# Weight slots of the first token pair made one group sooner, products placed between dependent sums, one block product moved

**Profiler page.** One profiled execution on the slowest core, in us unless ns is written; L12 is line 12 of the kernel. 1 busy time (PEld: TensorE's weight loads), 2 busy tenths in 40 slices (PEclk: granted clock), 3 DMA queues, 4 the chain that ended last, 5 costly groups with the idle time before them and its releaser, 6 DMA issues.

```text
span 1095.2 us, 13878 instructions
## 1 busy us (share of the span) xinstructions
PE 1083.5 (99%) x4888; PEld 901.3 (82%) x4888; DVE 820.9 (75%) x1251; ACT 577.9 (53%) x995; POOL 147.1 (13%) x166
## 2 busy tenths in 40 slices
PE   9999999999999999999999999999999999999998
PEld 8978777778887888887888887888888788898897
DVE  6898888886678776667887667877667877766876
ACT  8887655545554445454444455444555444545443
POOL 6341214410001110001110000110000111000000
PEclk9999999999999999999999999999999999999999
DMA  8724632454233334233333423332422333432430
GB/s 319 277 90 156 241 120 94 166 202 140 101 106 135 135 104 137 101 125 115 113 123 101 139 101 121 120 135 102 139 101 102 135 135 108 143 104 89 151 119 34
DMA packets 30437, 144.55 MB, mean 132 GB/s; under 512 B 3232, under 2 KB 4256, under 8 KB 30368
## 3 DMA queue, kind: packets, MB, share of 16 engines
q1 hardware_dynamic: 30368, 143.67, 37.9%
HBM read 119.14 MB, written 24.51 MB: 131 GB/s over the span
## 4 chain that ended last, share of the span: by engine, by line
PE 88%; DVE 5%; ACT 4%; issue 2%; DMA 0%; POOL 0%; DVEq 0%; SPq 0%; ACTq 0%; POOLq 0%
PE ps L1119 29%; PE ps L1123 28%; PE ps L1120 28%; PE ps L1147 2%; DVE u L872 1%; DVE ring L942 1%; ACT gp L597 1%; ACT blocks L603 1%; DVE u L866 1%; DVE blocks L878 1%; ACT ring L659 1%; PE ps L1143 0%; DVE second L919 0%; PE ps L1144 0%; PE ps L1142 0%
## 5 line engine op out<-in xcount | busy, mean ns | idle before, releaser
L1119 PE MATMUL ps<-yx,ring 128*128 128x512 f32 (+1 forms) x504 | 198.4, 394 | 4.9 <-DVE ring L942 2.4
L1123 PE MATMUL ps<-yx,ring 128*128 128x512 f32 (+1 forms) x504 | 194.6, 386 | 0.7 <-DVE yx L857 0.7
L1120 PE MATMUL ps<-yx,ring 128*128 128x512 f32 (+1 forms) x504 | 194.3, 386 | 0.0
L907 DVE TENSOR_TENSOR gp<-blocks,gp 128x512 fp32r<-128x512 f32 (+1 forms) x192 | 130.4, 680 | 73.9 <-ACT blocks L603 72.5
L621 ACT ACTIVATE gp<-second 128x512 fp32r<-128x512 f32 (+1 forms) x144 | 89.1, 623 | 134.4 <-DVE second L919 132.1
L597 ACT ACTIVATE gp<-blocks 128x512 fp32r<-128x512 f32 (+1 forms) x144 | 89.1, 619 | 131.7 <-DVE blocks L878 114.9
L1123 PE MATMUL ps<-gp,wo_hi 128*128 128x512 f32 (+1 forms) x384 | 148.0, 385 | 0.6 <-DVE gp L907 0.6
L1120 PE MATMUL ps<-gp,wo_lo 128*128 128x512 f32 (+1 forms) x384 | 147.9, 385 | 0.0
L1119 PE MATMUL ps<-gp,wo_hi 128*128 128x512 f32 (+1 forms) x384 | 147.9, 385 | 0.0
L866 DVE TENSOR_TENSOR u<-ps,s 128x512 f32<-128x512 f32 (+1 forms) x120 | 81.4, 678 | 87.0 <-PE ps L1123 73.1
L1119 PE MATMUL ps<-vx,ring 128*128 128x512 f32 (+1 forms) x336 | 130.7, 389 | 0.2 <-ACT blocks L603 0.2
(11 more groups left out here) (130 smaller groups left out, 1734.2 us busy)
## 6 DMA issues: line engine op xcount, KB each, us to landing
ring<-weight_slots SPq DMA_DIRECT2D x100, 896.0 KB, 4.5
weight_slots<-ring SPq DMA_DIRECT2D x20, 896.0 KB, 5.0
kq<-in_kq_dram SPq DMA_DIRECT2D x23, 512.0 KB, 5.1
v_raw<-in_v_dram SPq DMA_DIRECT2D x10, 512.0 KB, 4.8
out_dram<-second SPq DMA_DIRECT2D x5, 1024.0 KB, 8.8
piece<-in_w_out_dram SPq DMA_DIRECT2D x14, 256.0 KB, 3.3
w_in_raw<-in_w_in_dram SPq DMA_DIRECT2D x2, 1024.0 KB, 11.3
raw_gate<-in_w_gv_dram SPq DMA_DIRECT2D x6, 256.0 KB, 6.0
```

The lines of the kernel that those rows point to most:

```text
L907: nc.vector.tensor_tensor(g_block(group, b, 1), block_tile(group, b), g_block(group, b, 0).bitcast(F32), ALU.subtract).then_inc(g_split, 1)
L1119: nc.tensor.matmul(acc, w_h, x_h, start=start, stop=False, skip_group_check=more)
L1120: nc.tensor.matmul(acc, w_l, x_h, start=False, stop=False, skip_group_check=more)
L1123: return nc.tensor.matmul(acc, w_h, x_l, start=False, stop=stop, skip_group_check=more)
```

**Old kernel.**

| | before |
|---|---|
| median of 3 runs | 1097.62 us (1097.15 to 1098.2) |
| profiled execution, its time | 1096.97 us |
| profiled execution, its span | 1095.2 us |
| TensorE matmul busy | 1083.5 us (99%) |
| VectorE busy | 820.9 us (75%) |
| ScalarE busy | 577.9 us (53%) |
| GpSimd busy | 147.1 us (13%) |
| granted TensorE clock | 1.00 |

**Reference program.**

```python
# channel attention: q, k, v are [6016, 256]
qn = q / (norm(q, axis=0) + 1e-6); kn = k / (norm(k, axis=0) + 1e-6)
a = softmax(kn.T @ qn / tau)          # [256, 256]
x = v @ a
# block 1: w_in [256, 2048], w_out [2048, 256]
h = x @ w_in
y = maximum(0.01 * h, h) @ w_out
# block 2: w_gate, w_val [256, 1536], w_out2 [1536, 256]
out = (sigmoid(y @ w_gate) * (y @ w_val)) @ w_out2
```

**Patch.** In the first pair the slots of gate and value group 1 are both made behind the last h group, where before the one was made inside that group and the other in the middle of the y chain. The slot of gate group j + 1 is made during gate group j instead of during value group j, and GpSimd forms its sums one group sooner. The load of the sigmoid table moves behind the second y split. In all pairs the product of block 2 of a value group moves from the end of that group to between the sums u2 and u3 of the next gate group; in the last group of the last pair c22 stands ahead of the first product; and in every pair y_block(5, 2) moves from behind group_first of h group 7 to ahead of it.

```diff
--- before.py
+++ after.py
@@ -477,9 +477,9 @@
 
                 if n >= HG + 4:
                     if kind == "gate":
+                        pool.wait_ge(p_done, 4 * (k - 2) + 1)
+                    else:
                         pool.wait_ge(p_split, 4 * (k - 1))
-                    else:
-                        pool.wait_ge(p_done, 4 * (k - 1) + 2)
                 elif k > 2 or kind != "h":
                     pool.wait_ge(product_mm, 7 * min(X[group] - 3, HG - 1) + 2)
                 nc.gpsimd.tensor_tensor(s_1, a21, a22, ALU.add).then_inc(slot_step, 1)
@@ -502,8 +502,10 @@
                                 v_sums_(p + 1, n)
                             else:
                                 v_lo(p + 1, n - 4)
-                        if p == 0 and 1 < j + 1 < GG:
-                            slot_sums_((kind, 0, j + 1))
+                        if p == 0 and kind == "gate" and 1 < j + 1 < GG:
+                            slot_sums_(("value", 0, j + 1))
+                        if p == 0 and kind == "value" and j + 2 < GG:
+                            slot_sums_(("gate", 0, j + 2))
 
         @block.scalar
         def _(act):
@@ -698,8 +700,8 @@
             W_copy(5)
             slot_hi_(("h", 0, 1))
             g_evict(("h", 0, 0), 0)
+            g_evict(("h", 0, 0), 1)
             W_copy(6)
-            g_evict(("h", 0, 0), 1)
             g_evict(("h", 0, 0), 2)
             s1_copy(("h", 0, 1))
             g_evict(("h", 0, 0), 3)
@@ -719,23 +721,24 @@
                         for n in PIECES_BY[k][:1]:
                             piece_hi_(n)
                     g_evict(("h", p, k), 0)
-                    if p == 0:
+                    if p == 0 and k < HG - 1:
                         slot_hi_(MADE[k + (2 if k == 2 else 3)])
                     for b in range(1, 4):
                         g_evict(("h", p, k), b)
                     if p == 0:
                         if k == HG - 1:
-                            nc.scalar.activation(unread[:, 0:1], tau_c[:, 0:1], ACT.Sigmoid)
+                            slot_hi_(MADE[HG + 2])
+                            slot_hi_(MADE[HG + 3])
                         for n in PIECES_BY[k][k < HG - 1:]:
                             piece_hi_(n)
                         if k == 2:
                             slot_hi_(MADE[5])
                 y_hi_(p, 0)
-                if p == 0:
-                    slot_hi_(MADE[HG + 3])
                 y12_copy(p)
                 for m in Y_HI[1:6]:
                     y_hi_(p, m)
+                    if p == 0 and m == Y_HI[1]:
+                        nc.scalar.activation(unread[:, 0:1], tau_c[:, 0:1], ACT.Sigmoid)
                 s1_copy(("gate", p, 0))
                 y_hi_(p, 5)
 
@@ -748,11 +751,14 @@
                     if j > 0:
                         p_hi(("value", p, j - 1), 3)
                     sigmoid(gate, 0 if j == 0 else 1)
-                    sigmoid(gate, 2)
-                    sigmoid(gate, 3)
-                    s1_copy(value)
                     if p == 0 and 1 < j + 1 < GG:
                         slot_hi_(("gate", 0, j + 1))
+                    sigmoid(gate, 2)
+                    if j == 0:
+                        s1_copy(value)
+                    sigmoid(gate, 3)
+                    if j > 0:
+                        s1_copy(value)
                     if p == LAST and j == GG - 1:
                         for b in (1, 2, 0, 3):
                             p_hi(value, b)
@@ -1039,13 +1045,14 @@
                     g_lo(group, 2)
                     g_lo(group, 3)
                     if p == 0:
+                        if k == HG - 1:
+                            slot_lo_(MADE[HG + 2])
+                            slot_lo_(MADE[HG + 3])
                         for n in PIECES_BY[k][k < HG - 1:]:
                             piece_lo_(n)
                         if k == 2:
                             slot_lo_(MADE[5])
                 y_lo(p, 0)
-                if p == 0:
-                    slot_lo_(MADE[HG + 3])
                 y_sums_(p, 0)
                 y_lo(p, 3)
                 y_sums_(p, 1)
@@ -1061,17 +1068,22 @@
                 for j in range(GG):
                     gate, value, before = ("gate", p, j), ("value", p, j), ("value", p, j - 1)
                     if j > 0:
-                        first_sums(gate)
+                        u2_add(gate)
+                        p_mult(before, 2)
+                        u3_add(gate)
+                        c22_add(gate)
                         p_mult(before, 3)
                         p_lo(before, 2)
                         p_lo(before, 3)
                     last_sums(gate)
+                    if p == 0 and 1 < j + 1 < GG:
+                        slot_lo_(("gate", 0, j + 1))
                     u2_add(value)
                     u3_add(value)
                     if p == LAST and j == GG - 1:
+                        c22_add(value)
                         p_mult(value, 1)
                         c21_add(value)
-                        c22_add(value)
                         p_mult(value, 2)
                         p_lo(value, 1)
                         c12_add(value)
@@ -1088,11 +1100,10 @@
                     for b in first:
                         p_mult(value, b)
                     last_sums(value)
-                    if p == 0 and 1 < j + 1 < GG:
-                        slot_lo_(("gate", 0, j + 1))
                     for b in first:
                         p_lo(value, b)
-                    p_mult(value, 2)
+                    if j == GG - 1:
+                        p_mult(value, 2)
                     if p == 0 and 1 < j + 1 < GG:
                         slot_lo_(("value", 0, j + 1))
                 if p < LAST:
@@ -1349,11 +1360,11 @@
                         y_block(p, k - 1, 0)
                         y_block(p, k - 1, 1)
                     else:
-                        y_block(p, k - 2, 2)
                         y_block(p, k - 2, 3)
                     group_last(("h", p, k))
+                    if k < HG - 1:
+                        y_block(p, k - 1, 2)
                     if k < HG - 2:
-                        y_block(p, k - 1, 2)
                         y_block(p, k - 1, 3)
                 y_last(p)
                 for j in range(GG):
```

**Estimate beforehand.** TensorE, busy 99% of the span, bounds the kernel. Slots -3.2 us, y chain -1, h group 7 -0.5, products and tail 0 sum to -4.7 us; less 0.5 us for other waits this gives 1093.4 us, range 1091.3 to 1096.3.

**Effect.** Change in run time: -1.1%.

The changed kernel took 1085.34 us (median of 4 runs, 1084.94 to 1085.88) beside 1097.84 us for the kernel before (1097.15 to 1098.2); the ratio is 0.9887, 95% interval 0.9875 to 0.9899. That is 12.5 us less, where the forecast of 1093.4 us meant 4.2 us less than the 1097.62 us known then; the direction was right, the size was not.

What follows compares the result with a forecast made beforehand.

Steps and rivals of the forecast that it cites:

- The slots: Gate groups 2 to 5, first pair: making the slot's low half sooner takes all their waiting away, -3.2 us.
- The y chain: First pair, 20 us from 150: the chain costs 2 us; taking one slot out of its middle returns about half, -1 us.
- Products between the sums and the tail: Products moved between the sums, and the changed tail of the last group: 0 us.
- h group 7: The slot that leaves this group and the y block now separating groups 6 and 7: -0.5 us over all pairs.
- What comes back: 0.5 us taken off the summed gain of 4.7 us for what returns as other waits.
- The way to the other side: Inserted product delays c22 in 30 gate groups, adding 9 us, to 1102 us; slower by over 0.2% had chance 0.06.

**Why the prediction was wrong.**

**The main cause.** The change took 12.5 us off, from 1097.84 to 1085.34 us, since it ended five separate kinds of late matmul starts, and fewer than half of them are the slots'. A late start is what a matmul starts later after the one ahead of it than the usual 0.227 us (0.203 us in the last pair); their sum over the traces fell from 17.9 to 5.6 us. The slot schedule alone, with all else as before, took 1092.28 us beside 1096.67 us: 4.4 us. The rest comes from four small reorderings, three of which act in every pair. Each was put back alone in the changed kernel, and the late starts returned where they had been. With ScalarE's copy of product 0 (s1) in the first value group back behind the fourth sigmoid, 3.1 us returned at products 5 and 6 there and the kernel took 1088.26 us, 2.9 us more. With the third sum (c22) of the last group put back, product 6 waited 1.5 us again. With the product of block 2 back at the end of the value group, late starts rose by 1.9 us (1087.05 us). With the y block back behind the first products of h group 7, 1.3 us returned at that group (1086.58 us). The times of these four are compared with a kernel that ran on another occasion and are uncertain by about a microsecond; the late starts do not hang on that, as each is counted within one trace and stands at the product named.

**The slots: right.** It was said that the low half of the slot, 1.28 us of VectorE just ahead of the group that needs it, delays gate groups 2 to 5, and that the true cost is larger than the 2.4 us of listed waits because matmul rows overlap; 3.2 us were taken. The starts of those four groups were 3.55 us late before and are on time after. The Trainium skill, page "Perfetto Trace Analysis", section "Tensor Engine Instruction (MATMUL, LD_WEIGHTS)", says that TensorE's end times are a model and not observed; by that, starts and not idle time are to be compared, and the trace agrees: product 0 of gate group 2 shows 0.74 us of idle time and is 1.03 us late against the usual 0.227 us. Its first two rows in the kernel before, and the row ahead of them:

```profile
173.57 0.39 PE L1123 MATMUL ps<-gp,w_hi 128*128 128x512 f32 x1
174.69 0.50 PE L1119 MATMUL ps<-yx,ring 128*128 128x512 f32 x1 [0.74 <-DVE ring L942]
175.03 0.40 PE L1120 MATMUL ps<-yx,ring 128*128 128x512 f32 x1
```

The second of the two starts 0.34 us after the first, another 0.11 us late, and the third adds 0.01 us.

**The y chain: the reading wrong.** From a window of 20 us with nine matmuls too few (2 us) it was read that the chain between the last h group and gate group 0 loses 2 us, and that taking one slot out of it returns 1 us. The late starts of that window, named one by one, are 1.5 us at products 4 to 6 of gate group 0, which are as late after the change (the listed 0.7 us wait for a low half of y is part of them), 0.5 us at value group 0 and 0.2 us at gate group 1, which recur in every pair and have other causes. What the slot in the chain did cost, 0.5 us, stood 2 us ahead of the window. So this step returned 0.5 us where 1 us was taken.

**The step that failed first: a part of the diff was not priced.** The prediction's sum has terms for the slots, the y chain and h group 7, and zero for the moved product and the tail. The copy s1 of value group 0, moved ahead of the fourth sigmoid in all six pairs, was not in it at all. Before, ScalarE began it 0.61 us after product 0 ended; u2 and u3, two dependent sums that start 0.79 us apart, passed this on, and products 5 and 6 together came 0.5 us late in every pair, 3.1 us in all. After, the copy begins 0.04 us after product 0 and nothing is late. No idle time was listed for it before: matmul rows of 0.39 us start 0.23 us apart, so most of a delay of 0.26 us is hidden under the row ahead.

**Products between the sums and the tail: put at 0, measured 1.1 and 1.5 us.** The tail's price could be read off: the kernel before has one wait of 1.2 us for c22 there; the prediction put it at nothing without a reason. The wait view of the kernel before:

```profile
PE ps L1119 <- DVE second L878: 1.2, 1, 1.2
```

Its timeline: c22 (L878) stood behind a product (L919) and c21 (L884), and product 6 (last row) waited for it.

```profile
1082.25 0.62 DVE L919 TENSOR_TENSOR second<-ps,blocks 128x448 f32<-128x448 f32 x1 [0.51 <-PE ps L1123]
...
1082.79 0.62 DVE L884 TENSOR_TENSOR second<-ps,u 128x448 f32<-128x448 f32 x1
...
1083.32 0.61 DVE L878 TENSOR_TENSOR second<-ps,u 128x448 f32<-128x448 f32 x1
...
1083.99 0.47 PE L1119 MATMUL ps<-yx,ring 128*128 128x448 f32 x1 [1.25 <-DVE second L878]
```

In the changed kernel c22 is the first of the three:

```profile
1071.29 0.62 DVE L884 TENSOR_TENSOR second<-ps,u 128x448 f32<-128x448 f32 x1
...
1071.84 0.37 PE L1134 MATMUL ps<-yx,ring 128*128 128x448 f32 x1
1072.04 0.40 PE L1130 MATMUL ps<-yx,ring 128*128 128x448 f32 x1
```

c22 is over at 1071.91 and product 6 (last row) starts at 1072.04, 0.20 us after the matmul ahead.

**h group 7: right in kind, far too small.** 0.5 us were put on the slot that leaves the last h group of the first pair and on the y block that now separates that group from the one before. The slot's place alone had made one term of y_last 0.9 us late, and the group itself started 0.21 to 0.25 us late in each of six pairs, 1.3 us: 2.2 us, all on time after. Put back alone, the y block's place brought 1.3 us of it back.

**What comes back: 0.5 us were taken off, and little came back.** The slot schedule alone does give back 0.8 us, at products 5 and 6 of the first pair's gate groups. The moved product prevents it. With it put back ahead of u2, u2 of gate group 2 starts 1.67 us after product 1 ends; in the changed kernel it starts 0.80 us after it. What did come back is 0.2 us in h group 1 of the first pair, from the swap of g_evict and W_copy(6), which the prediction did not price either.

**The way to the other side: refuted.** It was said that the inserted product could delay c22 in 30 gate groups by 0.3 us each, 9 us, from a first-pair group where c22 ended 0.4 us ahead of product 6. The slack there was short because the low half of a slot and the product itself stood ahead of u2, and it is not the slack of the 30 groups: in gate groups 2 to 5 of the later pairs c22 ended 1.3 to 1.6 us ahead of product 6, and still ends 1.0 to 1.2 us ahead of it with the product in between. Where the slack is short, the product leaves its old place ahead of u2 free, so u2 starts sooner; with it put back the late starts rose by 1.9 us.

**What to carry to other kernels.**

When one engine is 99% busy with overlapping rows, its wait view hides most of what can be won: line up its instructions in program order, and look for starts that come later than the usual distance. Here that gave 17.9 us, where the largest entry of the wait view was 2.4 us. Price every moved line of a diff by the place it leaves and the place it takes, times the loops it stands in: a delay of 0.5 us in each of six pairs was worth nearly as much as four of 0.9 us behind waits that the profile names. In a chain of copy, sum, sum, product, put the copy that starts the chain ahead of work that is needed later.

**What was not expected of the hardware.**

Dependent sums of VectorE (u2 and u3, u3 and c22) start 0.79 us apart, operations that do not depend on each other 0.60 us, with rows of 0.68 to 0.69 us in both. So an independent product between two dependent sums adds 0.4 us to the chain and not 0.6 us. Changed kernel, gate group 1, u2, the product, u3, c22, the next product:

```profile
159.59 0.68 DVE L872 TENSOR_TENSOR u<-ps,s 128x512 f32<-128x512 f32 x1
160.19 0.68 DVE L925 TENSOR_TENSOR second<-second,blocks 128x512 f32<-128x512 f32 x1
...
160.78 0.68 DVE L878 TENSOR_TENSOR u<-ps,u 128x512 f32<-128x512 f32 x1
161.57 0.69 DVE L884 TENSOR_TENSOR blocks<-ps,u 128x512 f32<-128x512 f32 x1
162.18 0.68 DVE L925 TENSOR_TENSOR second<-second,blocks 128x512 f32<-128x512 f32 x1
```

Where operations of VectorE and GpSimd that both read two tiles of SBUF run at the same time, the one that starts second gets longer. Timeline of the changed kernel: a low half of a slot (L948) with GpSimd idle; a sum on v (L440) that GpSimd starts 0.15 us after the moved product; then a low half between two GpSimd sums (L486, L488), and the next such sum (L490):

```profile
139.72 1.08 DVE L948 TENSOR_TENSOR ring<-raw,ring 128x896 fp32r<-128x896 f32 x1
...
160.34 1.68 POOL L440 TENSOR_TENSOR v_raw<-v_raw 128x512 f32<-128x512 f32 x1 [1.23 <-DVE u L872]
...
187.42 0.91 POOL L486 TENSOR_TENSOR raw_gate<-raw_gate 128x128 f32<-128x128 f32 x1
...
187.94 1.34 DVE L948 TENSOR_TENSOR ring<-raw,ring 128x896 fp32r<-128x896 f32 x1
...
188.29 1.31 POOL L488 TENSOR_TENSOR raw_gate<-raw_gate 128x128 f32<-128x128 f32 x1
...
189.68 0.46 POOL L490 TENSOR_TENSOR raw_gate<-raw_gate 128x128 f32<-128x128 f32 x1
```

The slot's half, which starts during the sum of L486, went from 1.08 to 1.34 us, and the next GpSimd sum, which starts during the half, from 0.46 to 1.31 us. The moved product (at 160.19 in the rows above), which started first, kept its 0.68 us, and the sum on v took 1.68 us (this line's mean in the kernel before is 1.27 us). The moved product now runs just where GpSimd starts its work on v; before, u3 stood there, which reads one operand from PSUM. GpSimd's 35 low halves of v took 1270 ns each on average before and 1436 ns after, part of the rise of its busy time from 147.1 to 162.4 us with the same 166 instructions. No listed wait of TensorE names GpSimd's work on v. But such a meeting can reach TensorE: with the slot schedule alone the two low halves ahead of u2 of gate group 1 took 1.55 us beside a GpSimd sum and 1.28 us before, and product 5 there was 0.37 us late and not 0.11 us. The Trainium skill, page "SBUF — State Buffer", section "SBUF: two separate sides", describes a port pair shared by these two engines, which one instruction holds to its end while the other blocks; the trace agrees, in that the row that starts second gets longer, here by 0.26 and 0.85 us, and the product that starts first does not.

In the last pair (448 columns) matmuls start 0.2027 us apart, but in three kernels a stretch of some 100 to 300 matmuls had 0.2067 us, at different places, with the granted clock at 1.00. With the last group's c22 put back behind c21 this was 1.3 us, and all four runs of that kernel took 1087.75 to 1087.93 us. What sets it stays open.
